# Attention's value matmuls as sums of 16-bit products, and zero fills issued one at a time

**Trace summary.** The page is one execution under the profiler, slowest core; times in us unless marked ns, Lnnn a source line. Parts: engine busy times, 40 slices in busy tenths (PEclk is TensorE's granted clock), DMA queues, the critical chain, the costliest instruction groups (busy, mean ns, idle before and its releaser), DMA issues.

```text
span 1157.1 us, 17914 instructions
## 1 busy us (share of the span) xinstructions
PE 1091.4 (94%) x6224; PEld 907.6 (78%) x6225; DVE 417.0 (36%) x1045; ACT 378.1 (33%) x742; POOL 127.1 (11%) x156
## 2 busy tenths in 40 slices
PE   6999999927999999999959999999999999999998
PEld 4777777716889989889857887887887887887886
DVE  4655555482222242222435433223223223223222
ACT  4555555412221152112524442222222222222222
POOL 4001000047000020000324231001000000000000
PEclk9999999957999999999989999999999999999999
DMA  8565560557911116111121012002001000000000
GB/s 242 176 205 167 172 208 11 219 216 287 369 56 54 36 36 216 38 36 36 36 91 37 1 37 73 1 1 68 6 1 47 26 0 36 0 0 37 1 1 36
DMA packets 44419, 95.92 MB, mean 83 GB/s; under 512 B 7376, under 2 KB 11472, under 8 KB 43856
## 3 DMA queue, kind: packets, MB, share of 16 engines
q1 hardware_dynamic: 40368, 82.14, 21.2%
q0 software_dynamic: 4000, 13.11, 3.4%
HBM read 54.35 MB, written 40.89 MB: 82 GB/s over the span
## 4 chain that ended last, share of the span: by engine, by line
PE 89%; DVE 3%; DMA 2%; ACT 2%; POOL 1%; issue 1%; POOLq 0%; SPq 0%; DVEq 0%; ACTq 0%
PE banks L1423 22%; PE banks L1409 21%; PE banks L1358 13%; PE banks L1371 12%; PE banks L1222 7%; PE banks L1184 5%; PE banks L1203 5%; DMA w_raw<-in_w 2%; PE banks L1291 1%; PE banks L1346 1%; PE banks L1396 1%; PE banks L1233 1%; DVE g_lo L1151 1%; DVE g L1148 1%; ACT relu L742 1%
## 5 line engine op out<-in xcount | busy, mean ns | idle before, releaser
L1148 DVE SCALAR_TENSOR_TENSOR g<-relu,banks 128x512 f32<-128x512 f32 x96 | 66.0, 688 | 286.1 <-ACT relu L742 286.1
L742 ACT ACTIVATE relu<-banks,three 128x512 f32<-128x512 f32 x96 | 66.2, 690 | 294.1 <-PE banks L1409 294.1
L1423 PE MATMUL banks<-w_out_hi,g_hi 128*128 128x512 f32 x384 | 152.8, 398 | 2.9 <-DVE g_lo L1151 2.9
L1409 PE MATMUL banks<-yt_hi,w_in_hi 128*128 128x512 f32 x384 | 149.5, 389 | 1.5 <-DVE yt_lo L1130 1.5
L1423 PE MATMUL banks<-w_out_lo,g_hi 128*128 128x512 f32 x384 | 149.8, 390 | 0.0
L1423 PE MATMUL banks<-w_out_hi,g_lo 128*128 128x512 f32 x384 | 149.6, 390 | 0.0
L1409 PE MATMUL banks<-yt_hi,w_in_lo 128*128 128x512 f32 x384 | 149.4, 389 | 0.0
L1409 PE MATMUL banks<-yt_lo,w_in_hi 128*128 128x512 f32 x384 | 149.4, 389 | 0.0
L1358 PE MATMUL banks<-xe_hi,w_hi 128*128 128x256 f32 x448 | 129.3, 289 | 6.6 <-DVE xe_lo L1082 4.6
L1358 PE MATMUL banks<-xe_lo,w_hi 128*128 128x256 f32 x448 | 128.2, 286 | 0.0
L1358 PE MATMUL banks<-xe_hi,w_lo 128*128 128x256 f32 x448 | 128.2, 286 | 0.0
(11 more groups left out here) (186 smaller groups left out, 1577.6 us busy)
## 6 DMA issues: line engine op xcount, KB each, us to landing
qk_raw<-in_qk_t SPq DMA_DIRECT2D x16, 778.0 KB, 5.8
w_raw<-in_w SPq DMA_DIRECT2D x24, 512.0 KB, 9.2
x_sorted<-zeros SPq DMA_DIRECT2D x20, 512.0 KB, 7.0
xe<-x_sorted SPq DMA_DIRECT2D x14, 512.0 KB, 4.0
y_sorted<-ye SPq DMA_DIRECT2D x14, 512.0 KB, 3.1
v_raw<-in_v SPq DMA_DIRECT2D x16, 384.0 KB, 8.5
x_plain<-x_all SPq DMA_DIRECT2D x4, 1536.0 KB, 13.0
out_y<-od SPq DMA_DIRECT2D x6, 1024.0 KB, 4.3
```

The costliest lines, as they stand in the source:

```text
L742: nc.scalar.activation(relu3[:, j % 2, :], bank[j % 2][:], ACT.Relu, bias=three[:]).then_inc(f_relu, 1)
L1148: nc.vector.scalar_tensor_tensor(g6[:, j % 2, :], relu3[:, j % 2, :], 6.0, bank[j % 2][:], ALU.min, ALU.mult).then_inc(g6_ready, 1)
L1409: last = nc.tensor.matmul(bank[j % 2][:], w[:, c, j * P:(j + 1) * P], y[:, p, c, :], start=n == 0, stop=n == 3 * KC - 1)
L1423: last = nc.tensor.matmul(bank[4 + r][:], g[:, j % 2, r * P:(r + 1) * P], w[:, j, :], start=j == 0 and n == 0, stop=j == J2 - 1 and n == 2)
```

**Timings so far.**

| | before |
|---|---|
| median of 3 runs | 1162.0 us (1161.12 to 1162.32) |
| the profiled execution's own time | 1158.78 us |
| its span | 1157.1 us |
| TensorE busy, whole span | 1091.4 us (94%) |
| VectorE busy, whole span | 417.0 us (36%) |
| ScalarE busy, whole span | 378.1 us (33%) |
| GpSimd busy, whole span | 127.1 us (11%) |
| 60 to 100 us: TensorE, VectorE, ScalarE, GpSimd busy | 40.00, 21.30, 21.83, 3.12 us |
| 60 to 100 us: granted TensorE clock, DMA share | 1.00, 0.62 |
| 220 to 260 us: TensorE busy, granted clock | 19.14 us, 0.69 |

**Computes.**

```python
# q, k, v: [4, 8, 768, 64] fp32; n_sink 4, window 128
scores = scale * np.matmul(q, k.transpose(0, 1, 3, 2))
keep = is_sink | in_window
scores = np.where(keep, scores, -1000000000.0)
scores = scores - np.max(scores, axis=-1, keepdims=True)
a = np.exp(scores)
a = a / (np.sum(a, axis=-1, keepdims=True) + 1e-09)
attn = np.matmul(a, v).astype(np.float32)
# then _moe_ref (N 3072, D 512, E 8, F 1024) and _moe2_ref (512 -> 2048 -> 512)
```

**Change tried.** The transposed probabilities `pt` (fp32) are replaced by a high part `pt_hi` and a low part `pt_lo`, both fp16. ScalarE now copies every unit's bank into `pt_hi`; VectorE then subtracts and writes `pt_lo`. The values are split by GpSimd into three bf16 parts with four instructions where there was one. Each value matmul becomes five. The sinks' part of the bank goes to a tile of its own, `sink_t`, copied by ScalarE. SyncE waits for scores before each fill and load.

```diff
-        v_one = sf("v_one", [P, 2, 2, BLOCKS, DV])
+        v_one = [sf(f"v_one{q}", [P, 2, 2, BLOCKS, DV], BF16) for q in range(3)]
+        v_rest = sf("v_rest", [P, 2, BLOCKS, D])
...
-        pt = sf("pt", [P, BLOCKS, 4 * P])
+        pt_hi = sf("pt_hi", [P, BLOCKS, 4 * P], FP16)
+        pt_lo = sf("pt_lo", [P, BLOCKS, 4 * P], FP16)
+        sink_t = sf("sink_t", [P, P])
...
                 for i in range(PAIRS - 2):
-                    for r in range(2 * i, 2 * i + 2):
-                        fill(r)
+                    sp.wait_ge(scores, 2 * BLOCKS * i + 4)
+                    fill(2 * i)
+                    sp.wait_ge(scores, 2 * BLOCKS * i + 6)
                     load_v(i + 2)
+                    sp.wait_ge(scores, 2 * BLOCKS * i + 8)
+                    fill(2 * i + 1)
                     if i + 3 < PAIRS:
                         load_pair(i + 3)
...
-            nc.gpsimd.memset(v_one[:], 1.0)
+            nc.gpsimd.memset(v_one[0][:], 1.0)
+            nc.gpsimd.memset(v_one[1][:], 0.0)
+            nc.gpsimd.memset(v_one[2][:], 0.0)
...
-                nc.gpsimd.tensor_copy(v_one[:, i % 2, :, :, 0:D], v_raw[:, i % 2]).then_inc(v_ready, 1)
+                parts = [piece[:, i % 2, :, :, 0:D] for piece in v_one]
+                nc.gpsimd.tensor_copy(parts[0], v_raw[:, i % 2]).then_inc(v_step, 1)
+                pool.wait_ge(v_step, 3 * i + 1)
+                nc.gpsimd.tensor_tensor(v_rest[:], v_raw[:, i % 2], parts[0], ALU.subtract).then_inc(v_step, 1)
+                pool.wait_ge(v_step, 3 * i + 2)
+                nc.gpsimd.tensor_copy(parts[1], v_rest[:]).then_inc(v_step, 1)
+                pool.wait_ge(v_step, 3 * i + 3)
+                nc.gpsimd.tensor_tensor(parts[2], v_rest[:], parts[1], ALU.subtract).then_inc(v_ready, 1)
...
-            def copy_turned(t):
+            def high_turned(t):
                 i, u = t // BLOCKS, t % BLOCKS
                 act.wait_ge(turned, t + 1)
-                if i >= 1:
-                    act.wait_ge(pv_done, t - BLOCKS + 1)
-                nc.scalar.copy(pt[:, u, :], pt_bank[t % 2][:]).then_inc(copied_act, 1)
+                if t < UNITS:
+                    if i >= 1:
+                        act.wait_ge(pv_done, t - BLOCKS + 1)
+                    nc.scalar.copy(pt_hi[:, u, 0:columns(u)], pt_bank[t % 2][:, 0:columns(u)]).then_inc(pt_high, 1)
+                if u == 0 and i >= 1:
+                    if i >= 2:
+                        act.wait_ge(pair_summed, i - 1)
+                    nc.scalar.copy(sink_t[:], pt_bank[t % 2][:, 2 * P:3 * P]).then_inc(sink_copied, 1)
...
+            def low_turned_probs(t):
+                u = t % BLOCKS
+                w = 2 * P if u == 0 else 4 * P
+                dve.wait_ge(pt_high, t + 1)
+                if t >= BLOCKS:
                     dve.wait_ge(pv_done, t - BLOCKS + 1)
+                if u == 0 and t > 0:
+                    dve.wait_ge(sink_copied, t // BLOCKS)
+                nc.vector.tensor_tensor(pt_lo[:, u, 0:w], pt_bank[t % 2][:, 0:w], pt_hi[:, u, 0:w],
+                                        ALU.subtract).then_inc(pt_low, 1)
...
                     i, u = t // BLOCKS, t % BLOCKS
-                    if u == 2:
-                        copy_first(i)
-                    elif u == 4 and i >= 1:
+                    if 2 <= t < UNITS + 2:
+                        low_turned_probs(t - 2)
+                    if u == 4 and i >= 1:
                         normalize(i - 1)
-                    elif u == 5 and t < UNITS:
-                        copy_third(i)
...
-                        last = nc.tensor.matmul(dst, pt[:, u, n * P:(n + 1) * P], v_one[:, i % 2, a, kb, :],
-                                                start=u == 0, stop=False, skip_group_check=True)
+                        for step, (p, q) in enumerate(((pt_hi, 0), (pt_hi, 1), (pt_hi, 2), (pt_lo, 0), (pt_lo, 1))):
+                            last = nc.tensor.matmul(dst, p[:, u, n * P:(n + 1) * P], v_one[q][:, i % 2, a, kb, :],
+                                                    start=u == 0 and step == 0, stop=False, skip_group_check=True)
                         n += 1
```

More of the change, by code:

```diff
@@ L221, in attention_to_experts_program @@
         turned = sem("turned")
-        copied_act = sem("copied_act")
-        copied_dve = sem("copied_dve")
+        pt_high = sem("pt_high")
+        pt_low = sem("pt_low")
+        sink_copied = sem("sink_copied")
+        v_step = sem("v_step")
         sink_packed = sem("sink_packed")
@@ L312, in attention_to_experts_program @@
         CONSTS = 5
-        BY_DVE = (0, 3)
-        BY_ACT = tuple(u for u in range(BLOCKS) if u not in BY_DVE)
         W2_BY_DVE = 2
@@ L636, in exp, with columns @@
                                          bias=s_min[:, i % 2, u, a:a + 1], scale=-1.0).then_inc(exp_done, 1)
-            def copy_turned(t):
+            def columns(u):
+                return 2 * P if u == 0 else 4 * P
+            def high_turned(t):
                 i, u = t // BLOCKS, t % BLOCKS
                 act.wait_ge(turned, t + 1)
-                if i >= 1:
-                    act.wait_ge(pv_done, t - BLOCKS + 1)
-                nc.scalar.copy(pt[:, u, :], pt_bank[t % 2][:]).then_inc(copied_act, 1)
+                if t < UNITS:
[6 more added lines that the diff above has]
+                    nc.scalar.copy(sink_t[:], pt_bank[t % 2][:, 2 * P:3 * P]).then_inc(sink_copied, 1)
             def band_attention():
-                for t in range(UNITS + 1):
+                for t in range(UNITS + 2):
                     if t < UNITS:
                         exp(t)
-                    if t > 0 and (t - 1) % BLOCKS in BY_ACT:
-                        copy_turned(t - 1)
+                    if t > 0:
+                        high_turned(t - 1)
             def all_keys_head(n, b, h):
@@ L779, in mask_min @@
                                                    ).then_inc(masked, 1)
[L781 to L785, removed]
-                    dve.wait_ge(pv_done, t - BLOCKS + 1)
[L787 to L795, removed]
+            def low_turned_probs(t):
[3 more added lines that the diff above has]
+                if t >= BLOCKS:
+                    dve.wait_ge(pv_done, t - BLOCKS + 1)
+                if u == 0 and t > 0:
+                    dve.wait_ge(sink_copied, t // BLOCKS)
+                nc.vector.tensor_tensor(pt_lo[:, u, 0:w], pt_bank[t % 2][:, 0:w], pt_hi[:, u, 0:w],
+                                        ALU.subtract).then_inc(pt_low, 1)
             def normalize(i):
@@ L1185, in score, with wait_split @@
                                      qk_raw[rows, i % 3, S + lo:S + lo + w], start=True, stop=True).then_inc(scores, 1)
[L1187 to L1192, removed]
+            def wait_split(t):
+                if t < UNITS:
+                    pe.wait_ge(pt_low, t + 1)
             def turn(t):
@@ L1196, in turn @@
                 if t >= 2:
-                    wait_copied(t - 2)
+                    wait_split(t - 2)
                 if t < UNITS:
@@ L1216, in values @@
                         pe.wait_ge(pair_out, i)
-                wait_copied(t)
+                wait_split(t)
                 n = 0
@@ L1227, in sink_values @@
             def sink_values(i):
-                pe.wait_ge(copied_dve, len(BY_DVE) * (i + 1) + 1)
+                pe.wait_ge(sink_copied, i + 1)
                 if i == 0:
@@ L1232, in sink_values @@
                     rows = slice(32 * a, 32 * a + SROWS)
-                    last = nc.tensor.matmul(o_bank[a][:, 2 * DV:BLOCKS * DV], pt[rows, 0, 2 * P:3 * P],
+                    last = nc.tensor.matmul(o_bank[a][:, 2 * DV:BLOCKS * DV], sink_t[rows, :],
                                             v_band[rows, i].rearrange("p u d -> p (u d)"),
```

**Outcome.** New time over old: 0.9935, so faster.

The changed kernel took 1154.68 us (median of 8 runs, 1148.39 to 1157.86) against 1161.89 us before (8 runs, 1159.1 to 1163.25): a ratio of 0.9935, 95% interval 0.991 to 0.996. It is 7.2 us faster. Its profiled execution took 1148.39 us, the fastest of the eight, with a span of 1146.7 us, 10.4 us under that of before. So the trace shows a good run: the median lies 6.3 us over its profiled execution, that of before 3.1 us over its own (1158.78 us).

What follows compares the result with a forecast made beforehand. The prediction took TensorE alone to bound attention, 40.00 of 40 us busy. At 32 ns the 16 pairs save about 7 us and GpSimd gives back 2 us, from 1161.89 us before to 1157 us, range 1141 to 1177.

Steps and rivals of the forecast that it cites:

- The main cause: Attention's value matmuls on TensorE: 4.76 us a pair falls to some 3.5 us at 30 to 33 ns, 1.3 us less.
- The slower outcome: About 1172 us if 16-bit matmuls need 42 ns or more and VectorE then holds up the transposes; slower had chance 0.40.
- the forecast's own period for 42 ns: Attention's time per pair if a 65-column 16-bit matmul takes 42 ns: 12.7 us, against 12.42 us before.
- not all of it arrives: In attention VectorE's added subtractions bring it to some 11 us a pair; the period is 12.0 us at 32 ns.
- the spreading of the fills is worth nothing, as no transfer stood on the chain: In attention, issuing a pair's fills and loads at separate points gains nothing, since no transfer stood on the chain.
- GpSimd gives back 2 us: GpSimd's two more fills and longer first split of the values cost 2 us of the saving.
- The later stages keep the difference: The stages behind attention wait for it and so keep all the time saved there.

Runs made afterwards that it cites:

- short constants: The changed kernel with the three GpSimd fills of the value parts cut to the one column that is kept: 1144.18 us, ratio 0.9871 to the kernel before.
- the kernel before with more code: The kernel before plus 2283 TensorE waits for long-reached semaphores, behind each value matmul and each transpose: 1279.08 us, ratio 1.1015.

**Why the prediction was right, and which steps were not.**

The kernel got 7.2 us faster because the value matmuls take TensorE less time: between the first and the last of them 19.2 us were saved (172.2 us instead of 191.4). Of these, 5.3 us went at the start and 3.5 behind attention in the profiled executions, and 3.2 because the median of the changed kernel lies further over its profiled execution.

**The main cause, that TensorE's value matmuls get cheaper, was right.** Attention was bound by TensorE alone, 40.00 of 40 us busy. A value product cost 216 ns in fp32 (two records of 108 ns) and costs 5 x 30.4 = 152 ns in 16 bits, 1.41 us less in each of 16 pairs. The forecast took 30 to 33 ns and 1.3 us. That this term sets the time is shown by leaving two of the five products out while VectorE's work and all waits stayed: the pair fell from 11.15 to 9.89 us and the kernel from 1153.1 to 1127.0 us. The slower outcome that the forecast named, 1172 us if a 16-bit matmul took 42 ns or more, did not come, since it took 30.4 ns; the forecast's own period for 42 ns, 12.7 us instead of 12.42, and its 2 us at the start give about 1168 us, so nearly 4 us of that price are not in its sum. The Trainium skill, "TensorE: Matmul & The Clock Gate", section "Back-to-back issue gap", gives N / 2.4 + 2.5 ns for an isolated matmul at full clock, 29.6 ns for 65 columns, and says that in a stream with weight loads this counts too little at small N. This trace, each matmul with its own weight load, has 30.4 ns, 0.8 ns more.

**The step "not all of it arrives" was wrong.** The forecast said that VectorE, at some 11 us a pair, would hold up the transposes and leave a pair at 12.0 us, 7 us saved in all. VectorE was busy for 8.8 us a pair, and the pair took 11.15 us: 1.27 of TensorE's 1.41 us arrived. TensorE's saving alone, 12.42 - 1.3 = 11.1 us a pair, would have been the right forecast. The 11 us came from adding record lengths: the two records of a mask, 0.42 and 0.08 us, overlap, and a mask with its accumulator comes every 0.35 us, not 0.51. The window of before was near: 21.30 of 40 us busy, 6.6 us in 12.42, plus about 2.6 us for the new work, is 9.2 us.

**The step "the spreading of the fills is worth nothing, as no transfer stood on the chain" was wrong, and it is the one that could have turned the result round.** With the 16-bit products and the transfers of a pair at once the kernel took 1176.95 us, slower than before; with the transfers spread it took 1153.1 us beside it. On the kernel before the same spreading gave a ratio of 1.0003. It is worth 24 us only together with the new products. With the transfers at once TensorE stopped five times in attention for 1.16 to 3.04 us, waiting for nothing the profile shows. Each stop came with the DMA engines full then or just before (a share of 1.02 at the one at 90.72 us) and ended 1.4 to 1.6 us after a packet of the instruction queue had landed, and the stops lie exactly 1024, 1024, 256 and 1024 of TensorE's instructions apart. After four of the five TensorE then ran partly at 1.2 GHz. When the same 325 columns a product were streamed by two wide matmuls instead of five narrow ones (a kernel that no longer computes attention), the instruction packets of attention fell from 20 to 13, the gaps were gone, and the transfers at once cost nothing (1141.35 us against 1143.45 spread). So the cause is TensorE's code arriving late behind the fills, in blocks of 256 instructions. A chain read from the kernel before could not show this wait, because its TensorE asked for less code: a packet every 15 us in attention, against every 9 us. The Trainium skill, "Advanced Engine Details and Errata", section "ISA Cache", gives a cache line of 16 KB, 256 instructions, and 128 KB in all on TensorE. The runs agree with the line: 16 KB a packet (0.79 MB in 48), 2283 added instructions brought 9 packets, and the gaps lie whole numbers of 256 instructions apart. How many lines TensorE holds no run here shows.

**The step "GpSimd gives back 2 us" was too small, and most of the miss isn't shown to be the change's.** In the profiled executions the first value matmul came 5.3 us later. Of this, 2.67 us are two more fills of 1.39 us ahead of the first scores. The rest is that TensorE stayed at half pace (four score matmuls in 1.24 us instead of 0.71) until about 22 us, where in the trace of before it had left it by 13.7. GpSimd's longer first split, which the forecast named, was not it: with the fills cut to one column the split stayed, the first value matmul came at 17.31 us, and the kernel took 1144.2 us, about 9 us less. Nor is the longer half pace shown to belong to the change: with all the fills and the transfers at once it ended early, and on the kernel before with spread transfers it lasted until about 20 us. What sets its length stays open.

**"The later stages keep the difference" was wrong by a little.** Attention ended 13.9 us earlier and the kernel 10.4 us in the profiled executions. Of the 3.5 us, 3.2 were lost in the dense layer, where the granted clock of the first 42 us was 0.90 instead of 0.96 and TensorE had a gap of 1.20 us. In the second profile of the same kernel 5.4 us were lost, 3.8 of them before that layer. Two gaps, of 1.9 to 2.0 us in the first expert's tiles, where the DMA share was 1.0, and of 1.1 to 1.2 us in the dense layer, stand in both profiles and neither in the kernel before nor in those with wide matmuls, though the code of these stages is the same. Why is not shown.

The total of 1157 us was near 1154.7 because the misses cancel, which is luck: 12 us too little saved in the pairs against 3 too little given back at the start, 3.5 in the later stages, and 3 by which the median lies further over the profiled execution than before (6.3 against 3.1 us). What these last are stays open. Code that comes late in some runs and not in others would fit: the kernels with 48 instruction packets spread over 6 to 11 us, those with 44 or 66 value matmuls a pair and 30 to 33 packets over 2 to 4. But the kernel before with spread transfers, with 30 packets, spread over 7 us in ten runs, and no execution near the upper end of the changed kernel's was profiled, so this isn't shown. A half pace of another length, which moved the start by 2.6 us between kernels, could be part of it too.

**What to carry to other kernels.**

A change that splits few long matmuls into many short ones also multiplies the code that TensorE needs per microsecond, and that code comes through the same DMA engines as the data: look at the instruction queue's packets, and keep transfers from filling all DMA engines for several microseconds at a time while such a stretch runs. A gap in which the engine waits for nothing that the profile shows ("issue") while the DMA share is at 1.0 is the sign, and stronger still if such gaps lie a whole number of 256 instructions apart. And load an engine in a forecast by its busy time in a window, not by the sum of its record lengths, which overlap.

**What the runs showed of the hardware that was not expected.**

- With transfers at once and 16-bit products, gaps of 2 to 3 us in TensorE's stream were paid twice: after the one at 90.72 us the granted clock went to 0.50 at 96 us, a group of four score matmuls took 1.17 instead of 0.64 us, and full pace came back at about 102 us. Five gaps of 12.0 us in sum came with 23.8 us more between the first and the last value matmul. After the shortest, 1.16 us, the granted clock stayed at 1.00.
- At the start, with the same order of TensorE's first instructions, half pace had ended 3.6 us after the first score in the kernel before, in that with short constants, in that with three products and in the changed kernel with transfers at once, but only 7 to 10 us after it in both profiles of the changed kernel, in both wide kernels and in the kernel before with spread transfers, and some 6 us after it in the kernel before with more code. Neither the fills nor the 16-bit products sort these; the page's granted clock read 1.00 all the while, so only the lengths of the records (1.24 against 0.71 us) show it.
- Waiting for semaphores that were reached long ago is not free on TensorE: some 143 added instructions a pair lengthened a pair from 12.4 to about 20 us, with a granted clock of 0.56 from 100 to 140 us, so that the price of a wait alone can't be read from it.
- A fill on GpSimd takes as long for bf16 as for fp32: 1.39 us for 1560 elements a partition either way.
